# VectorE's order in the first two attention tiles: tile 0's masks ahead of the second unit's running sum

**Profiler page.** How to read it: one execution, slowest core, us unless ns; L and a number is a source line. 1 busy time by engine, 2 the same in 40 slices (tenths; PEclk the granted TensorE clock), 3 DMA queues, 4 the chain that set the end, 5 groups by cost and what they waited for, 6 DMA issues and landing times.

```text
span 1031.1 us, 15278 instructions
## 1 busy us (share of the span) xinstructions
PE 998.7 (97%) x6390; PEld 890.4 (86%) x6390; DVE 440.0 (43%) x905; ACT 335.2 (33%) x618; POOL 277.1 (27%) x162
## 2 busy tenths in 40 slices
PE   4999989899999999999999999999999999999998
PEld 4887778799999999999999998888888888888887
DVE  6899985222323222221222236534434344344332
ACT  7766542221222222221222224433333333333322
POOL 1004755816070614325070722201102011010000
PEclk9999989999999999999999999999999999999999
DMA  9998535524142331404142232201101011010000
GB/s 350 398 420 322 206 124 208 167 96 148 51 135 87 111 112 56 158 32 150 50 156 67 85 127 77 62 1 62 31 31 46 16 51 43 3 59 1 31 1 31
DMA packets 33482, 112.48 MB, mean 109 GB/s; under 512 B 4352, under 2 KB 17792, under 8 KB 28672
## 3 DMA queue, kind: packets, MB, share of 16 engines
q0 software_dynamic: 10032, 60.56, 16.6%
q1 hardware_dynamic: 23376, 50.88, 13.9%
HBM read 76.82 MB, written 34.60 MB: 108 GB/s over the span
## 4 chain that ended last, share of the span: by engine, by line
PE 89%; DVE 6%; issue 2%; DMA 1%; ACT 1%; POOL 1%; SPq 0%; DVEq 0%; ACTq 0%
PE bank L1018 22%; PE bank L1043 19%; PE bank L1068 19%; PE bank L1080 19%; PE bank L1000 2%; DVE ft L1211 1%; PE bank L1039 1%; PE bank L1038 1%; PE bank L904 1%; DVE am L1255 1%; PE bank L958 1%; POOL expert_rows L497 1%; PE bank L913 1%; PE bank L1055 1%; PE bank L933 1%
## 5 line engine op out<-in xcount | busy, mean ns | idle before, releaser
L1443 DVE SCALAR_TENSOR_TENSOR g_lo<-bank,g_hi 128x384 fp32r<-128x384 f32 x128 | 71.4, 557 | 325.9 <-ACT g_hi L692 325.8
L1043 PE MATMUL bank<-slots,g_hi 128*128 128x384 f32 x768 | 196.4, 336 | 0.0
L1080 PE MATMUL bank<-g_hi,slots 128*128 128x512 f32 x576 | 192.8, 390 | 0.0
L692 ACT ACTIVATE g_hi<-bank 128x384 fp32r<-128x384 f32 (+1 forms) x128 | 66.3, 518 | 362.1 <-PE bank L1039 190.0
L1018 PE MATMUL bank<-dx_hi,slots 128*128 128x448 f32 (+1 forms) x768 | 173.2, 361 | 2.3 <-DVE dx_lo L1435 1.2
L1068 PE MATMUL bank<-dx_hi,slots 128*128 128x512 f32 x576 | 148.6, 393 | 0.6 <-DVE dx_lo L1624 0.6
L1018 PEld LDWEIGHTS bank<-dx_hi,slots 128*128 128x128 f32 x768 | 137.6, 191 | 8.9 <-DVE dx_lo L1435 1.4
L1043 PEld LDWEIGHTS bank<-slots,g_hi 128*128 128x128 f32 x768 | 139.5, 188 | 2.6 <-DVE d_out L1607 0.2
L1043 PE MATMUL bank<-slots,g_lo 128*128 128x384 f32 x384 | 129.0, 336 | 0.0
L1080 PEld LDWEIGHTS bank<-g_hi,slots 128*128 128x128 f32 x576 | 108.2, 188 | 22.3
L1068 PEld LDWEIGHTS bank<-dx_hi,slots 128*128 128x128 f32 x576 | 106.6, 188 | 22.0 <-issue 0.9
(11 more groups left out here) (140 smaller groups left out, 1104.9 us busy)
## 6 DMA issues: line engine op xcount, KB each, us to landing
raw_w<-w_all POOLq DMA_DIRECT2D x20, 1536.0 KB, 6.8
qk<-qk_t SPq DMA_DIRECT2D x11, 1024.0 KB, 9.7
expert_rows<-raw_w POOLq DMA_DIRECT2D x6, 1536.0 KB, 10.8
xg<-expert_rows SPq DMA_DIRECT2D x16, 576.0 KB, 4.2
expert_outs<-d_out SPq DMA_DIRECT2D x48, 192.0 KB, 2.0
vt<-v_pad SPq DMA_DIRECT2D x12, 512.0 KB, 11.7
ft<-f_t SPq DMA_DIRECT2D x11, 512.0 KB, 7.4
out<-d_out SPq DMA_DIRECT2D x18, 256.0 KB, 2.2
```

The costliest lines, as they stand in the source:

```text
L692: nc.scalar.activation(g_hi[:, s % 2, 0:n], pDH[s % 2][:, 0:n], ACT.Relu).then_inc(m_hhi, 1)
L1043: done = mm(pD[j][:, 0:D], g_part[:, s % 2, first:first + P], w_part, start=c == 0 and q == 0, stop=c == FK - 1 and q == 2)
L1080: done = mm(pD[j][:, :], slots[:, at:at + P], g_part[:, s % 2, :], start=c == 0 and n == 0, stop=c == FC - 1 and n == 2)
L1443: done = vec.scalar_tensor_tensor(g_lo[:, s % 2, 0:whole], pDH[s % 2][:, 0:whole], 0.0, g_hi[:, s % 2, 0:whole].bitcast(F32), ALU.max, ALU ...
```

**Old kernel.**

| what | before |
|---|---|
| time, median of 3 runs | 1037.13 us (1032.28 to 1039.44) |
| the profiled execution | 1032.82 us, of which the span 1031.1 us |
| TensorE busy | 998.7 us, 97% of the span |
| VectorE busy | 440.0 us, 43% |
| ScalarE busy | 335.2 us, 33% |
| chain that ended last | PE 89%, DVE 6%, issue 2%, DMA 1%, ACT 1%, POOL 1% |

**Reference program.**

```python
def _attn_ref(q, k, v, f_logit) -> np.ndarray:
    B, H, S, D = q.shape
    f = 1.0 / (1.0 + np.exp(-f_logit))
    state = np.zeros((B, H, D, D), dtype=np.float32)
    y = np.zeros_like(q)
    for t in range(S):
        state = f[:, :, t, :, None] * state + np.einsum('bhd,bhe->bhde', k[:, :, t], v[:, :, t])
        y[:, :, t] = np.einsum('bhd,bhde->bhe', q[:, :, t], state)
    return y.astype(np.float32)
...
def reference(**kwargs):
...
    x = np.ascontiguousarray(attn_out.transpose(0, 2, 1, 3)).reshape(B * S, H * D)
    x = _moe_ref(x=x, **moe_kwargs)
    return _moe2_ref(x=x, **moe2_kwargs)
```

**Modification.** A new function, `first_tiles`, holds VectorE's work for tiles 0 and 1 in an order of its own, and the loop starts at tile 2. The masks become a function that both use. In the order before, the same calls ran as: `sum_up(1)`, `masks(0)`, `scale_keys(1)`, `scale_queries(1)`, `sum_up(2)`, `new_state(0)`, `masks(1)`, `scale_keys(2)`, `new_state(1)`, `scale_queries(2)`, `keep_scores(0)`. The other engines' programs stay as they are.

```diff
--- before.py
+++ after.py
@@ -1248,17 +1248,30 @@
                     dve.wait_ge(state_added, n - i // CHUNKS)
                     vec.tensor_tensor(kept[:, :, :], kept[:, :, :], faded, ALU.mult).then_inc(state_ready, 1)
 
-            def attention(i):
-                w, odd = divmod(i, UT)
+            def first_tiles():
+                masks(0)
+                sum_up(1)
+                new_state(0)
+                masks(1)
+                scale_keys(1)
+                scale_queries(1)
+                sum_up(2)
+                new_state(1)
+                scale_keys(2)
+                scale_queries(2)
+                keep_scores(0)
+
+            def masks(i):
                 dve.wait_ge(a_ps, i + 1)
                 for j, ps in enumerate((pA0, pA1)):
                     vec.tensor_tensor(am[:, j, :, :], ps[:, :].rearrange("p (a c) -> p a c", a=PAIRS),
                                       causal, ALU.mult).then_inc(masked, 1)
+
+            def attention(i):
+                w, odd = divmod(i, UT)
+                masks(i)
                 for n in FIRST_W_LOW.get(i, ()):
                     first_w_low(n)
-                if i == 0:
-                    scale_keys(1)
-                    scale_queries(1)
                 if odd and w + 2 < NU:
                     scale_keys(w + 2)
                 elif not odd and w + 2 < NU:
@@ -1468,8 +1481,8 @@
             tile_sum_up(1, f_log, f_summed)
             tile_scale(0, tile_grow, tile_k, tile_q)
             tile_scale(1, grow_ready, k_scaled, q_scaled)
-            sum_up(1)
-            for i in range(NT):
+            first_tiles()
+            for i in range(UT, NT):
                 if i == 7:
                     dve.wait_ge(route_in, 16)
                     dve.wait_ge(noise_in, 16)
```

**After the run.** About level: a run takes 0.27% more time than it did.

The changed kernel took 1038.33 us (median of 22 runs, 1034.57 to 1041.7) and the kernel before 1035.28 us (22 runs, 1032.28 to 1039.44). The ratio is 1.0027, with a 95% interval of 1.0015 to 1.0039: slower by 2.8 us, 1.6 to 4.0. A second comparison, in the last set of experiments, gave 1.0041 (1.0025 to 1.0057).

A forecast was written before the change was run, and what follows sets the result against it. After the first 20 us TensorE was taken as the bound. A wait for ScalarE (+0.1 us) and a low clock (about +0.9 us) gave +1.0 us: 1037.1 + 1.0 = 1038 us, range 1033 to 1042.

The forecast's parts named there:

- Tile 0's masked product starts 2.5 us earlier and takes 1.07 us: First tiles, TensorE: product with the values starts near 15.1, not 17.63 us, and takes 1.07 us, not 1.98.
- The whole gain is lost again in a wait for ScalarE: Tile 1's state product needs ScalarE's copy `yT`, now ending near 22.4 us; the 2.5 us are lost, net +0.1 us.
- TensorE idles from 17.3 to 21.0 us and the clock falls after it: First tiles: TensorE is idle from about 17.3 to 21.0 us, and the low clock is expected after that.
- The low clock costs +0.9 us: After that idle stretch: state product 1.55 us against 1.09, half as much again on the next two groups; about +0.9 us.
- The sum is carried to the end: The +1.0 us from the first tiles reaches the kernel's end, because TensorE is the bound.
- loads that slip unit for unit: Attention: decay-logit loads go out 1 to 1.6 us later; twelve slips of about 1 us give 1049; slower over 1%: 0.03.
- A slow TensorE in the old order's own gap: Old order, after TensorE's 2.66 us idle: masked product took 1.98 us, not the usual 1.07; no separate time term counted.

**Why the prediction was right, and which term was too small.**

The change let VectorE mask tile 0 before it sums the decays of the second unit, and moved the scaling of that unit's keys and queries behind the masks of tile 1. The prediction was 1038 us against 1037.1, no change within 1%, by the sum of +0.1 us for a wait on ScalarE and +0.9 us for a low clock. Measured were 1038.33 against 1035.28 us, ratio 1.0027 (1.0015 to 1.0039), 2.8 us slower. That the predicted time lies within 0.4 us of the measured one is luck: it started from the median of three runs, 1.85 us above that of 22, and added 1.8 us too little.

**The main cause of the 2.8 us is TensorE's clock.** In the new order TensorE runs out of work after the scores of tile 1, for 3.5 us and, after one short group of transposes, for another 0.9 us. Behind that its granted clock falls to the lower of its two levels (0.50, 1.2 GHz), and the groups that follow take up to twice as long. In three executions of this head, tile 4 was late by 1.44, 4.25 and 4.32 us, and by tile 20 nothing of it had been made good (115.76, 118.48 and 118.52 us against 114.26). With useless matmuls in the gaps, so that the clock stayed at 1.00 there, the head took 25.74 us to tile 4's scores, as in the kernel before (25.73). With only the head filled, the changed order took 1037.56 us and the old one 1038.04. When the gaps at the end of the attention were filled as well, under both orders, the kernels took 1033.98 us (changed) and 1034.96 us (old), 0.9992 (0.9981 to 1.0004) and 0.9995 (0.9982 to 1.0007) of the kernel before. The changed kernel as it is took 1039.91 us beside them. With the late gaps alone filled the changed order stayed 2.1 us behind the old (1037.66 and 1035.53 us). So the loss goes with the gaps in the head, and filling them takes it away, to within the 1 to 2 us that 12 runs of each resolve.

Point by point:

- *Tile 0's masked product starts 2.5 us earlier and takes 1.07 us.* Right: it started 2.4 us earlier and took 1.14 us (1.09 in the later executions).
- *The whole gain is lost again in a wait for ScalarE.* Right: the product with the state of tile 1 began 11.25 us after tile 0's scores, and 11.24 us before. ScalarE had the factors of unit 1, a logarithm and an exponential ahead of the copies that TensorE needs. With the two copies put ahead of them, that product began after 9.30 us, and the kernel took 0.9994 (0.9978 to 1.0010) of the time before.
- *TensorE idles from 17.3 to 21.0 us and the clock falls after it.* Right: it idled for 3.47 us, until 21.47, which is 20.92 counted as in the profile before. The group right behind it still ran at full clock, and the next, behind 0.90 us more, at the low one.
- *The low clock costs +0.9 us.* This is the term that was mis-sized. The prediction took +0.46 us for the product with the state, from one row near the attention's end (1.55 against 1.09 us), and about as much again for the next two groups. That group had run at the low clock in its second part only: from 140.0 to 141.5 us the granted clock averaged 0.66. Wholly at the low level the product took 1.97 us, +0.88 us, and the first three groups together cost 1.41 us. And the low clock did not end there in every execution: it lasted over seven groups in two others, 4.30 us in the one added up.
- *The sum is carried to the end.* Right as far as tile 20; behind it the time differs from execution to execution, in the kernel before too. From tile 4's scores to tile 20's it took 88.5 us before, 88.6 and 88.5 us in two executions of the changed kernel.
- *If slower, by loads that slip unit for unit.* No such thing: those same 88.5 us show no slip.
- *A slow TensorE in the old order's own gap.* The prediction counted nothing for it in the time and gave no reason; that holds: there the masked product and the scores ran low (1.98 + 1.86 us), but the next group waited for VectorE's state in any case. With that gap filled the two took 2.25 us and tile 2 started no earlier (14.94 against 14.95 us).

The range (1033 to 1042) held the time mostly because it was wide. The low-clock term should have had a range of its own, since one and the same head ran low for about 3.4 us in one execution and about 10 us in two others.

The Trainium skill, "TensorE: Matmul & The Clock Gate", section "HAM oscillation — how this bites in real kernels", describes matmul bursts that start cold after a wait has let the clock drop. The trace agrees for the product with the state, 1.97 us where it takes 1.09 us with the gaps ahead of it filled, and not for the transposes right behind the longest wait, which took 0.63 us.

**What to carry to other kernels.**

To move an engine's work forward pays only up to the next thing that its consumer waits for. Follow the consumer to that wait before counting the gain; here it was ScalarE, whose copies stand behind other work in its order, and that wait took back all of the 2.4 us. Where a reordering turns one gap of TensorE (2.7 us here) into longer ones (3.5 and 0.9 us), look also at where the slow work behind the gap falls: behind the old gap it was hidden by another wait, behind the new one it stood on the chain. A useless matmul in a gap is a cheap test for this, since it leaves the order of all other work as it is and takes only the low clock away. It has to fit the gap: when ScalarE's copies were put early and the gap was 2.56 us, the same added matmuls held the product with the state back by 1.3 us (10.60 against 9.30 us).

**What the runs showed of the hardware that was not expected.**

- The same head, with the same idle stretch, ran low for about 3.4 us in one execution and for about 10 us in two others, in the longer case through 9.5 us of work without a gap (scores of tile 4 at 27.17, 29.98 and 30.05 us). The kernel before, and both orders with their head gaps filled (ScalarE's order unchanged), had the same time to tile 2 and to tile 4 within 0.03 us.
- The clock had not fallen yet at the end of the longest gap: the transposes right behind 3.47 us of idling still took 0.63 us, as at full clock (0.66), and the group after them, behind 0.90 us more, was low.
- A shorter gap was enough in the old order: behind 2.66 us of idling the masked product took 1.98 us, with the granted clock at 0.50 from 17.6 to 21.0 us.
- Added work in a gap can make a kernel faster: with eight useless matmuls of 128x384 and one of 128x256 around the attention's end the old order took 0.9984 (0.9969 to 0.9998) of its time.
- Left open: the old order with only its early gap filled took 1.0022 (1.0006 to 1.0039), with a head of the same length. With the late gaps filled too it was 0.9995. When the clock falls at the attention's end may be the reason: the mean granted clock of the 12 executions with only the early gap filled was 0.9867, no higher than the 0.9869 of the kernel before beside them, though the low stretch in the head was gone from the profile. Where the other low time came in is not shown.
